# Linear-attention units, a mixture and an ELU layer on one core: states every 64 tokens, scores a unit ahead, small levels on ScalarE, last layer by channels

### Which function is being tuned?

```python
# r, k, v: (2, 8, 768, 48)   w, u: (8, 48)
for t in range(S):
    cur = einsum('bhd,bhe->bhde', u[None] * kt, vt)
    y[:, :, t] = einsum('bhd,bhde->bhe', rt, state + cur)
    state = w[None, :, :, None] * state + einsum('bhd,bhe->bhde', kt, vt)
x = y.transpose(0, 2, 1, 3).reshape(1536, 384)
p = domain_probs / (domain_probs.sum(-1, keepdims=True) + 1e-9)      # (1536, 4)
for e in range(4):                                                   # w1 (4, 384, 1024), w2 (4, 1024, 384)
    out += p[:, e:e+1] * (maximum(x @ w1[e], 0) @ w2[e])
h = out @ w_in                                                       # w_in (384, 2048)
y = where(h > 0, h, exp(minimum(h, 0)) - 1) @ w_out                  # w_out (2048, 384)
```

### Which lines change?

- Units: the level of 128 is dropped; states are carried every 64 tokens instead (four to a unit), each made of two matmuls, one per head, over 64 tokens; the products with the state are on 64 columns. The natural-layout rows are ordered by 64 tokens and copied in two pieces, not one.
- Units 0 to 3 alternate between two PSUM banks for the output, `am` has four buffers, and the scores of unit u + 1 are issued ahead of the outputs of unit u.
- For units 1 to 4 ACT makes the levels 4 and 8 of keys and queries, 12 instructions a unit, instead of DVE.
- ACT's queue issues the first transfers of `nat`, `un` and `ident`; the first weights are loaded later.
- POOL makes `ks` of a unit first, then the low weights of two blocks, then the products.
- The PE order around `update` is another in the first unit of a tile; `sums` comes earlier on DVE.
- The second layer of the ELU groups makes channels by tokens (nine matmuls of 512 columns a block) as the experts do, instead of tokens by channels (twelve of 384). `elu_tile` on DVE and the stores follow this layout, and the host transposes the output.

```diff
--- before.py
+++ after.py
+SC = CH // 2
...
-LV = [4, 8, 16, 32, 64, 128]
+PARTS = TW // SC
...
+LV = [4, 8, 16, 32, 64]
...
+HS = SC // 2
...
+SMALL = 2
-WHI_AT = [2, 3, 3, 4, 4, 5, 5, 6]
-WLO_UNIT = [3, 4, 4, 5, 5, 6, 6, 7]
+WHI_AT = [2, 3, 4, 4, 5, 5, 6, 6]
+WLO_UNIT = [3, 3, 4, 4, 5, 5, 6, 6]
...
-        am = sb("am", [P, 2, LW])
-        st = sb("st", [DP, GP, 3, D2])
+        am = sb("am", [P, 4, LW])
+        st = sb("st", [DP, GP, PARTS + 1, D])
...
+        def y_bank(u):
+
+            return psW2[1] if u < LAG and u % 2 else psY
...
+
+        def by_act(u):
+
+            return 1 <= u <= LAG
+
+        def added(u, i):
+
+            c, odd = divmod(i, 2)
+            bank, at = (y_bank(u), TW) if not odd else (psW2[0], 0) if u <= LAG else (psA[0], LW)
+            return bank[:, at + c * D:at + (c + 1) * D]
...
-                sp.dma_start(nat[b][HB:P, K_BEFORE:, :].rearrange("p a s -> p (a s)"),
-                             nat_rows[v, 0:HB, K_NOW * CW:]).then_inc(nat_in[b], 16)
+                for p in range(0, P, SC):
+                    sp.dma_start(nat[b][p + HS:p + SC, K_BEFORE:, :].rearrange("p a s -> p (a s)"),
+                                 nat_rows[v, p:p + HS, K_NOW * CW:]).then_inc(nat_in[b], 16)
...
             for v in range(1, NU):
+                wait(pool, nat_in[home(v)], 48 * loads(v))
+                keys_for_states(v)
+                for f in range(U8):
+                    if WLO_UNIT[f] == v - 1:
+                        split(0, f)
                 products(v)
-                keys_for_states(v)
                 queries_for_states(v)
                 values(v)
-                for f in range(U8):
-                    if WLO_UNIT[f] == v:
-                        split(0, f)
...
-                for l in range(NL):
+                for l in range(SMALL if by_act(v) else 0, NL):
...
-                if a >= 2:
-                    dve.wait_ge(o_mm, a - 1)
+                if a >= 4:
+                    dve.wait_ge(o_mm, a - 3)
...
+            def states(u):
+                g = u % GP
+                dve.wait_ge(u_mm, u + 1)
+                for i in range(PARTS):
+                    s = part(u, i)
+                    if s == LAST:
+                        continue
+                    new = added(u, i)[0:DP, :]
+                    if s == 0:
+                        ins = nc.vector.tensor_copy(st[:, g, 1, :], new)
+                    else:
+                        dve.wait_ge(st_done, states_to(u, i - 1) if i else states_to(u - GP))
+                        ins = nc.vector.scalar_tensor_tensor(
+                            out=st[:, g, (s + 1) % (PARTS + 1), :], in0=st[:, g, s % (PARTS + 1), :],
+                            scalar=pw[:, g:g + 1, SC:SC + 1].rearrange("p g n -> p (g n)"), in1=new,
+                            op0=ALU.mult, op1=ALU.add)
...
+            queries(1)
+            mask(0)
+            mask(1)
+            for u in range(LAG):
+                states(u)
+                mask(2 * u + 2)
+                mask(2 * u + 3)
+                if u == 1:
+                    gates()
+                if u:
                     evacuate(u - 1)
-                if u < NU:
+                dots(u + 1)
+                keys(u + 2)
+                queries(u + 2)
+            for u in range(LAG, KS):
+                if u <= NU:
+                    evacuate(u - 1)
+                if LAG < u < NU:
                     mask(2 * u)
                     mask(2 * u + 1)
-                    state(2 * u)
-                    state(2 * u + 1)
-                if u + 1 < NU:
+                if u < NU:
+                    states(u)
+                if LAG < u < NU - 1:
                     queries(u + 1)
+                t, r = divmod(u - LAG - 1, GP)
+                if t >= 0 and r == GP - 1:
+                    sums(t)
                 for i in range(2):
                     j = 2 * (u - LAG) + i
...
+            def small_levels(v):
+                b, g = v % 2, v % GP
+                act.wait_ge(rk_in[home(v)], 32 * loads(v))
+                if v >= 2:
+                    act.wait_ge(a_mm, 2 * v - 2)
+                for l in range(SMALL):
+                    n = LV[l]
+                    for e in range(n // 2):
+                        nc.scalar.activation(lvl(kc[:, b, l, :], n // 2)[:, :, e], first(kT[home(v)], n)[:, :, e],
+                                             ACT.Copy, scale=power(g, n // 2 - 1 - e))
+                        ins = nc.scalar.activation(lvl(rs[:, b, l, :], n // 2)[:, :, e],
+                                                   second(rT[home(v)], n)[:, :, e], ACT.Copy, scale=power(g, e))
+                ins.then_inc(small_done, 1)
...
+            act.dma_start(nat[0][:, 0:NOW, :].rearrange("p a s -> p (a s)"), nat_rows[0]).then_inc(nat_in[0], 16)
+            for p in range(0, P, SC):
+                act.dma_start(nat[0][p + HS:p + SC, K_BEFORE:, :].rearrange("p a s -> p (a s)"),
+                              nat_rows[0, p:p + HS, K_NOW * CW:]).then_inc(nat_in[0], 16)
+            act.dma_start(un[:, :, :].rearrange("p i d -> p (i d)"), u_row.broadcast_to([P, GP * D2])).then_inc(
+                un_in, 16)
+            act.dma_start(ident[:, :], ident_in).then_inc(ident_got, 16)
...
+            small_levels(1)
             for u in range(KS):
                 if 1 <= u <= NU:
                     evacuate(u - 1)
+                if by_act(u + 2):
...
-                    pe.wait_ge(st_done, states_to(2 * u - 1))
-                    pe.wait_ge(xlo_done, u)
+                    pe.wait_ge(st_done, states_to(u - 1))
+                    pe.wait_ge(xlo_done, u if u >= LAG else u - 1)
+                if u > LAG:
+                    pe.wait_ge(am_done, 2 * u + 1)
                 for c in range(2):
-                    if chunk(2 * u + c)[4] < LAST:
-                        pe.matmul(psY[0:DP, TW + c * D2:TW + (c + 1) * D2], ks[:, u % 2, c, 0:DP],
-                                  nat[home(u)][:, V_NOW, c * D2:(c + 1) * D2], start=True, stop=True,
-                                  skip_group_check=True).then_inc(u_mm, 1)
+                    for swap in range(2):
+                        for i in range(2):
+                            hd = i ^ swap
+                            if part(u, 2 * c + i) < LAST:
+                                mm = pe.matmul(added(u, 2 * c + i)[HP * hd:HP * hd + D, :],
+                                               ks[SC * i:SC * (i + 1), u % 2, c, hd * D:(hd + 1) * D],
+                                               nat[home(u)][SC * i:SC * (i + 1), V_NOW,
+                                                            c * D2 + hd * D:c * D2 + (hd + 1) * D],
+                                               start=True, stop=True, skip_group_check=True)
+                mm.then_inc(u_mm, 1)
...
+                if a >= 2:
+                    pe.wait_ge(am_done, a - 1)
...
+                for i in range(2):
+                    s = part(u, 2 * c + i)
+                    if s:
+                        for hd in range(2):
+                            rows = slice(HP * hd, HP * hd + D)
+                            mm = pe.matmul(y[rows, SC * i:SC * (i + 1)], st[rows, g, s % (PARTS + 1), :],
+                                           r0[rows, u % 2, c * CH + SC * i:c * CH + SC * (i + 1)],
+                                           start=False, stop=True, skip_group_check=True)
...
+                tile_start = u % GP == 0
+                second_step(j - 2)
+                if tile_start:
+                    second_step(j - 1)
+                else:
+                    first_step(j)
+                if u < NU:
+                    update(u)
+                if tile_start:
+                    first_step(j)
+                else:
+                    second_step(j - 1)
+                first_step(j + 1)
...
+                    if u < LAG:
+                        scores(2 * u + 2)
+                        scores(2 * u + 3)
                     local(2 * u)
                     local(2 * u + 1)
                     output(2 * u)
                     output(2 * u + 1)
-                    if u + 1 < NU:
+                    if LAG <= u < NU - 1:
                         scores(2 * u + 2)
...
+            def second_layer(G, i, f):
+                for o in range(KT):
+                    if f == 0:
+                        pe.wait_ge(w_free, KT * v + o + 1)
+                    cols = slice((KT + o) * P, (KT + o + 1) * P)
+                    mm = three(psW[o][:, 0:TT], w_hi[:, f, cols], w_lo[:, f, cols],
+                               h_hi[:, r, :], h_lo[:, r, :], f == 0, f == U8 - 1)
+                    if f == U8 - 1:
+                        mm.then_inc(w_mm, 1)
...
-    out = nc.dram_tensor("out", (TOK, DM), F32, kind="ExternalOutput").ap()
+    out = nc.dram_tensor("out", (DM, TOK), F32, kind="ExternalOutput").ap()
```

More of the change, by code:

```diff
@@ L44 @@
 NT = TOK // TT
-NS = TT // P
 RAW = 4
@@ L51 @@
 T_LEAD = TG - NT
```

(100 more changed lines are left out.)

121 lines of the change are left out of this document (39 added, 82 removed).

### What does the profiler show before the change?

One profiled execution on the slowest core, in us unless ns is written; L12 is line 12 of the kernel. 1 busy time (PEld: TensorE's weight loads), 2 busy tenths in 40 slices (PEclk: granted clock), 3 DMA queues, 4 the chain that ended last, 5 costly groups with the idle time before them and its releaser, 6 DMA issues.

```text
span 722.9 us, 14694 instructions
## 1 busy us (share of the span) xinstructions
PE 707.0 (98%) x5777; PEld 625.1 (86%) x5777; DVE 341.1 (47%) x803; ACT 174.5 (24%) x305; POOL 200.0 (28%) x252
## 2 busy tenths in 40 slices
PE   7799999999989999999999999999999999999997
PEld 4699999999988888888888888888789999898987
DVE  7867776667422132332413142432465455645444
ACT  1231111111124110231111321213342324422231
POOL 7897654555316000260000430003500004400000
PEclk9999999999999999999999999999999999999999
DMA  8846544434145000030000220001400001001001
GB/s 232 238 136 213 172 136 118 131 111 130 29 138 169 1 0 0 24 129 20 0 0 0 87 87 0 0 0 42 132 1 0 0 0 65 23 0 44 11 32 44
DMA packets 26446, 48.73 MB, mean 67 GB/s; under 512 B 3824, under 2 KB 13856, under 8 KB 26272
## 3 DMA queue, kind: packets, MB, share of 16 engines
q1 hardware_dynamic: 26400, 48.10, 21.8%
HBM read 44.53 MB, written 2.38 MB: 65 GB/s over the span
## 4 chain that ended last, share of the span: by engine, by line
PE 95%; DVE 2%; issue 1%; DMA 1%; SPq 0%; ACT 0%; DVEq 0%
PE psW L790 10%; PE psW L792 9%; PE psW L791 9%; PE psH L790 8%; PE psH L792 8%; PE psH L791 8%; PE psA L792 6%; PE psA L791 6%; PE psA L790 6%; PE psY L839 5%; PE psA L815 4%; PE psY L792 3%; PE psY L791 3%; PE psY L790 3%; PE psY L849 1%; PE psP L790 1%
## 5 line engine op out<-in xcount | busy, mean ns | idle before, releaser
L396 POOL TENSOR_TENSOR w_lo<-raw,w_hi 128x768 fp32r<-128x768 f32 x48 | 90.3, 1894 | 358.1 <-ACT w_hi L689 358.1
L790 PE MATMUL psH<-x,w_hi 128*128 (+1 forms) x324 | 111.4, 344 | 0.9 <-issue 0.9
L792 PE MATMUL psH<-x,w_lo 128*128 (+1 forms) x324 | 111.5, 344 | 0.0
L791 PE MATMUL psH<-x,w_hi 128*128 (+1 forms) x324 | 111.5, 344 | 0.0
L790 PE MATMUL psW<-h_hi,w_hi 128*128 128x256 f32 (+1 forms) x288 | 100.9, 351 | 2.0 <-DVE acc L570 2.0
L791 PE MATMUL psW<-h_lo,w_hi 128*128 128x256 f32 (+1 forms) x288 | 97.0, 337 | 0.0
L792 PE MATMUL psW<-h_hi,w_lo 128*128 128x256 f32 (+1 forms) x288 | 97.0, 337 | 0.0
L618 DVE SCALAR_TENSOR_TENSOR h_lo<-psA,h_hi 128x512 fp32r<-128x512 f32 x36 | 24.9, 692 | 102.1 <-ACT h_hi L711 102.1
L792 PE MATMUL psA<-x,w_lo 128*128 x180 | 70.4, 391 | 0.0
L791 PE MATMUL psA<-x,w_hi 128*128 x180 | 70.3, 391 | 0.0
L790 PE MATMUL psA<-x,w_hi 128*128 x180 | 70.0, 389 | 0.0
(11 more groups left out here) (117 smaller groups left out, 1257.1 us busy)
## 6 DMA issues: line engine op xcount, KB each, us to landing
raw<-in_w_units SPq DMA_DIRECT2D x48, 384.0 KB, 3.1
arena<-in_rows SPq DMA_DIRECT2D x20, 288.0 KB, 2.9
arena<-in_v_l SPq DMA_DIRECT2D x20, 288.0 KB, 4.1
arena<-p_scratch SPq DMA_DIRECT2D x1, 2304.0 KB, 8.4
out<-acc SPq DMA_DIRECT2D x12, 192.0 KB, 1.9
arena<-in_k_t SPq DMA_DIRECT2D x20, 112.0 KB, 2.0
arena<-in_r_t SPq DMA_DIRECT2D x20, 112.0 KB, 2.2
arena<-in_rows SPq DMA_DIRECT2D x20, 96.0 KB, 3.2
```

Of the source, the lines that this page charges most:

```text
L396: nc.gpsimd.tensor_tensor(w_lo[:, f, :], raw[:, f % RAW, :], w_hi[:, f, :].bitcast(F32), ALU.subtract).then_inc(w_done, 1)
L790: pe.matmul(o, a_hi, b_hi, start=start, stop=False, skip_group_check=True)
L791: pe.matmul(o, a_hi, b_lo, start=False, stop=False, skip_group_check=True)
L792: return pe.matmul(o, a_lo, b_hi, start=False, stop=stop, skip_group_check=True)
```

### How long did it take before?

| | |
|---|---|
| median of 3 runs | 725.68 us (725.43 to 726.09) |
| the profiled execution: time, span | 724.71 us, 722.9 us |
| PE busy | 707.0 us, 98% of the span |
| PEld (weight loads) busy | 625.1 us, 86% |
| DVE busy | 341.1 us, 47% |
| POOL busy | 200.0 us, 28% |
| ACT busy | 174.5 us, 24% |
| chain that ended last | PE 95%, DVE 2%, issue 1%, DMA 1% |

### Faster or slower?

Change in run time: -0.35%.

The changed kernel takes 723.0 us (median of 7 runs, 721.8 to 723.8) against 725.7 us (median of 7, 723.9 to 726.3) of the kernel before: ratio 0.9965, 95% interval 0.9953 to 0.9976. That is 0.35% faster, 2.7 us where 12 were forecast. Single executions of over 1700 us (one of the kernel before and one of the second experiment's kernel) are left out of every time in this text.

The account below looks back on a forecast made before the run. It took DVE and POOL to bound units 0 to 3, with PE waiting, and PE to be the chain after, at 8.45 us a unit. 4.5 + 0.5 + 7.4 - 1 + 0.5, about 12 us less, gave 713.7 us, range 709.0 to 719.0.

Parts of the forecast that it names:

- DVE's lighter first units: Units 0 to 3: 0.6 us less DVE work in a unit and some hidden waits, together 4 to 5 us.
- the first loads: Start of the kernel: first loads through a second queue may give another 0.5 us.
- smaller units under PE: Second stretch, PE the chain: fewer score and output matmuls, 0.37 us less a unit for 20 units, 7.4 us.
- the last layer: ELU layer: nine matmuls of 512 columns instead of twelve of 384, 48 times, 0.5 us less.
- 1 that POOL would take back: Units 4 to 6: POOL, 19.39 us busy of 20, may take back about 1 us.
- The way to the other side: State steps in a row and POOL's order delay every `local` 0.7 us in 24 units, 16.8 us: 730 us; slower 0.05.

Follow-up runs that it names:

- the second experiment's kernel: The changed kernel with the low part of unit 3's output taken on DVE ahead of unit 4's dot products; 721.5 us, ratio 0.9955.

### Why was the prediction wrong?

A unit is 256 tokens of two heads. Its `local` is the first matmul of its output on PE, and the time from one local to the next is what the unit takes. For each unit POOL makes `ks` (keys for the state), products (on which DVE's dot products wait) and `r0` (queries for the state).

The prediction said 713.7 us, 12 us less: 4.5 from DVE's lighter first units, 0.5 from the first loads, 7.4 from smaller units under PE, 0.5 from the last layer, less 1 that POOL would take back. The direction was right and the size was not: 723.0 us, 2.7 us less, lies outside the range of 709 to 719.

**The main cause: two parts of the change that were counted as small or helpful cost 9.3 us.** These are the order of POOL, which puts two low-weight splits ahead of the products of units 4 to 7, and the first transfers on ACT's queue. With the splits put back alone the kernel took 717.2 us, with ACT's first transfers given back to SP as well 713.7 us (ratio to before 0.9834, 0.9814 to 0.9855). That this is the forecast's number is luck. Of the 10.7 us by which the trace of that kernel is shorter than the one before, only 2.2 lie up to the local of the last unit, where the forecast had 11.4 (4.5 + 0.5 + 7.4 - 1), and 8.5 behind it, where it had 0.5.

**POOL's share was sized as 1 us and is 5.8** (4.9 by the ratios to the kernel before, 0.9965 and 0.9898). The step read POOL's 19.39 us busy of 20 as a mild limit, from the share alone. What matters is the loop that POOL's order feeds: the rows of unit k stand in SP's queue behind keys and queries of unit k + 1, which wait for POOL's `r0` of unit k - 1; then come the transfer, `ks`, products, `r0`. In the changed kernel, SP's queue and POOL over one turn of the loop:

```profile
65.78 0.34 SPq L321 DMA_DIRECT2D arena<-in_k_t  x1
...
66.70 0.37 SPq L329 DMA_DIRECT2D arena<-in_rows  x1
...
70.67 0.59 POOL L441 TENSOR_TENSOR ks<-arena,pn 128x192 f32<-128x192 f32 x1 [3.19 <-DMA arena<-in_rows]
71.22 0.59 POOL L430 TENSOR_TENSOR rk<-arena 128x192 f32<-128x192 f32 x1
...
72.87 0.73 POOL L450 TENSOR_TENSOR arena<-arena,pw 112x256 f32<-112x256 f32 x1
...
73.68 0.49 SPq L321 DMA_DIRECT2D arena<-in_k_t  x1
```

7.9 us a turn, under PE's 8.1 us a unit, but with next to no slack: the splits ahead of unit 7's products, the last of them waiting for its own transfer, moved that unit's products from 55.3 us (before) to 63.3 us, unit 7 took 11.1 us, and until 113 us three more units took 8.5, 9.3 and 8.8 us. Before, up to 94 us, a turn of 7.5 to 7.8 us ran under units of 8.25 and stayed hidden. A part of the longer turn may be the rows' copy in two pieces: from the start of the rows' first transfer to POOL's first instruction on them it is 3.97 us in the turn shown and 3.59 before, and SP issues one transfer of 0.4 us more; no run tested this alone. With the splits put back the turn was no shorter (8.0 us from `ks` to `ks`), but `ks` of unit 8 began 4 us earlier (66.7 against 70.7 us), and that lead kept the loop hidden. Loading the rows ahead of the keys and queries, with the splits left as changed, cut the same stalls and gave 717.8 us, which shows that it is this loop and not the work of POOL as such. The new waits and the eight small matmuls (16 records) of the state update, the other suspects, did not make the stalls by themselves: both of these kernels keep them.

**The first units: faster in themselves, lost at both ends.** The forecast took 4.5 us off the stretch from the first scores to the first matmul of layer one. That stretch got longer, 28.1 us (11.55 to 39.67) instead of 25.5. In its middle the gain is there: from unit 0's local to unit 3's 15.6 us instead of 18.6; how much of it is DVE's lighter work, the second bank or the scores ahead, no run separates. But unit 0 began 1.7 us later, and unit 4 came 12.4 us behind unit 3 instead of 6.5. The scores of unit 1 now stand ahead of unit 0's local, and they waited 0.7 us for the small levels on ACT, which was busy for 9.48 of 10 us there: the work taken off DVE cost PE that much at the start. The later hole (PE idle for 6.5 us) is DVE's in-order queue: dot products of unit 4 waited for POOL, and unit 3's low part, which PE needed and whose input was ready at 33.5 us, stood behind them until 38.2. POOL's splits are the smaller part of it: with them put back the hole was still 4.7 us, and 4.4 us in the kernel of 713.7 us. It was not the bound by itself: with that low part moved ahead of the dot products, unit 4 began 2.6 us earlier, unit 7 no earlier than in the changed kernel, and the time was 721.5 us, within the noise of the changed kernel's.

**The first loads cost 3.5 us instead of giving 0.5** (717.2 to 713.7 us; 4.6 by the ratios 0.9898 and 0.9834; the two kernels differ in these transfers alone). The step took a second queue for a gain in itself. `ident`, issued at 2.6 us on ACT's queue instead of 3.7 on SP's, took 6.6 us to land instead of 4.3, so that PE's transposes began at 9.3 instead of 8.1 us: SP in the meantime issued the keys, queries and rows of unit 1. With all on SP's queue, and `ident` ahead of unit 1's keys and queries again, they began at 7.2. The Trainium skill, page "DMA: Bandwidth & Descriptors", section "Issuing engines are not separate DMA queues", says that transfers started by different engines end up on the same 16 DMA engines and interleave. The landing times, 6.6 us with both queues and 4.3 with one, agree. Only about half of the lead that this gave at unit 3's local (2.3 of 4.9 us) is the earlier start; most of the rest is a stop of PE of 2.3 us in unit 1's scores that did not occur any more, and its cause is open.

**The smaller units under PE gave 4.6 us, not 7.4.** A full unit fell from 8.44 to 8.10 us (0.34, against 0.37 forecast), but 12 of the 19 steps from unit 4 to unit 23 are of units without one state product or one update, and those fell only from 8.22 or 8.25 to 7.98 or 8.10. The 19 steps took 158.0 us before and would take 153.4 at the new pitches (15 of 8.10, 4 of 7.98); the stalls of the loop, 5.6 us, made them 159.0. The step took one full unit for all, and 20 units for 19 steps. No run undid the smaller units alone: these times are read from the two traces.

**The stage behind the last unit gave 4.5 us that the sum didn't have.** PE stood still for 2.5 us there before, 2.0 of them for the gated sums, and the granted clock was 0.69 from 205 to 210 us; both are gone. With only the sums put back at the end of DVE's unit the kernel took 729.1 us. In that kernel the wait of 2.0 us came back and the lower clock did not. So the 2.0 us are shown to be the sums, and why the clock fell before stays open; the rest of what that kernel lost came at the other tiles.

**The last layer gave 3.6 us, not 0.5.** The step took 0.232 us for a matmul of 512 columns from the mixed layer itself (2.09 us for nine), where nine of them and twelve of 384 (2.10 us) come to the same. In the changed kernel all 18 of a block start every 0.227 us, so that both halves of a block take 2.04 us: 0.06 us of the gain is the new form and 0.05 the first layer's nine, which are the same matmuls as before. The price of the new form stood in the same trace, in the expert tiles, which already had it: 32.6 us a tile, 4.08 a block, against 33.36 and 4.17 of the ELU layer. Four of the six tiles gained 0.6 to 0.7 us each and the first and third less (0.45 and 0.22 us); with 0.2 at the end that makes the 3.6.

The way to the other side that was named, the four state steps in a row and POOL's order holding back every `local` by 0.7 us, did not occur in this form: from unit 13 on, all units but one (8.4 us) run at 7.98 to 8.10 us. But POOL's splits ahead of the products, which it named, were half right: they cost up to 3 us in unit 7 and some in the next few units, not 0.7 in each.

### What carries over to other kernels?

Before an instruction moves in one in-order queue, follow what stands behind it on every engine and in the queue of transfers: a loop through queues with 0.2 us of slack a turn was invisible in the busy shares (POOL 28%) and broke with a few late blocks. An early start on a second queue of transfers added no bandwidth here; what the first matmul waits for must be ahead of the rest over both queues together. And when a form of instruction is to replace another, look first for a stage of the same trace that already uses it.

### What did the runs show of the hardware?

- A chain of matmuls at the full clock starts one of 384 columns every 0.175 us, one of 512 every 0.227 us and one of 256 every 0.12 us. By an estimate from these three, about 0.01 to 0.02 us of each does not depend on the columns (0.0004 us a column). Twelve of 384 against nine of 512 is 0.06 of the 0.1 us a block that the last layer gained. Beside the twelve of 384, the ones of 512 started every 0.232 us. The Trainium skill, "TensorE: Matmul & The Clock Gate", section "Back-to-back issue gap", puts the gap of an isolated matmul at the columns over 2.4 GHz plus 2.5 ns, an estimate of 0.216 us for 512 columns; the trace has 0.227 us. For a sustained stream with weight loads the same section of the Trainium skill has about 131 ns at 512 columns; the chain measured here is such a stream and keeps 0.227 us.
- PE stopped in the middle of a series of small matmuls for 1.2 us in the kernel before and 1.7 us after, with no releaser in the trace, while the DMA engines' share was over 1.0. With all first loads on SP's queue (share 0.93 from 10 to 20 us) it did not. A share over 1.0 is not enough: that kernel without the stop has 1.07 from 22 to 26 us and no such stop. In each of the seven traces with the stop, one packet of 0.02 MB of a queue that the profile calls instruction moved between 17.5 and 19 us, at most 1.6 us ahead of the stop; in the trace without the stop the first such packet moved between 13 and 14 us. So the supply of instructions is a suspect; the cause was not settled.
- Behind PE's hole of 6.5 us in the changed kernel the matmuls of 256 columns started every 0.21 us, at half the clock (the 1.2 GHz level), and from 42.4 us on every 0.12 us: about 1 us more on top of the hole.
